# A gated recurrence with a feed-forward layer: plain part of 896 tokens, then eleven full tiles in one stream over both batches

### What does this kernel compute?

```python
# x, f_logit: (2, 6080, 256); lower_bound: (256,); w_in: (256, 2048); w_out: (2048, 256)
sig = 1.0 / (1.0 + np.exp(-f_logit))
f = lower_bound + (1.0 - lower_bound) * sig
i = 1.0 - f
h = 0                                   # one state for each batch and channel
for t in range(S):
    h = f[:, t] * h + i[:, t] * x[:, t]
    y[:, t] = h
x = y.reshape(B * S, D)                 # 12160 tokens
h = x @ w_in
relu6 = np.clip(h + 3.0, 0.0, 6.0)
g = h * relu6 / 6.0
return g @ w_out
```

### Which lines change?

The plain part becomes 896 tokens (384 and 512), and the stream has eleven tiles of 1024 tokens that run through batch 0 and on into batch 1. The sixth has 64 tokens of batch 0 and 960 of batch 1, so that its loads, its first scans and its store are in two pieces. There is one carry in place of one for each batch. The halves of a tile are its first and its last 512 tokens, without interleaving. The rounding of the two first-half operands waits for the first scan alone; the store of y goes by halves. Four gates (two of the head's second piece, two of the first tile) go from VectorE to ScalarE. The order in which the weights are prepared during the head changes on all three engines.

```diff
-    STEPS = -(-S // (2 * N))
-    FIRST_SPAN = S - (STEPS - 1) * 2 * N
-    TILES = STEPS * B - 1
+    TILES = (B * S - N) // (2 * N)
+    PLAIN = B * S - TILES * 2 * N
-    HEAD_N = (FIRST_SPAN - N, N)
+    HEAD_N = (PLAIN - N, N)
...
-        def half_span(t):
-            return FIRST_SPAN // 2 if t == 0 else N
+        def pieces(t, begin=0, end=2 * N):
+
+            tile = PLAIN + t * 2 * N
+            out = []
+            for b in range(B):
+                lo, hi = max(tile + begin, b * S), min(tile + end, (b + 1) * S)
+                if lo < hi:
+                    out.append((b, slice(lo - b * S, hi - b * S), slice(lo - tile, hi - tile)))
+            return out
...
-        def runs(row, h, t):
-            return row[:, 0:2 * half_span(t)].rearrange("p (r h e) -> p r h e", h=2, e=run(t))[:, :, h, :]
+        def half_tokens(h):
+            return slice(h * N, (h + 1) * N)
...
# ScalarE
                 if o == A11_B11:
-                    act.wait_ge(state_ready[0], 2 * (t + 1))
-                elif o in (A12_B21, S4_B22):
+                    act.wait_ge(state_ready[0], 2 * t + 1)
+                elif o == A12_B21:
+                    act.wait_ge(state_ready[1], 2 * t + 1)
...
+            def first_gate(k):
+                act.wait_ge(drive_ready[k], 1)
+                nc.scalar.activation(z_sb[:, k], z_sb[:, k], ACT.Identity, bias=one[:],
+                                     scale=lb_minus_one[:, k:k + 1]).then_inc(gate_ready[k], 1)
...
# VectorE, scan
-                nc.vector.tensor_tensor_scan(x_sb[:, k, at], z_sb[:, k, at], x_sb[:, k, at], before,
-                                             ALU.mult, ALU.add).then_inc(state_ready[k], 1)
+                for b, of, at in pieces(t, h * N, (h + 1) * N):
+                    if of.start == 0:
+                        before = zero[:, k:k + 1]
+                    elif h == FIRST:
+                        before = carry[:, k:k + 1]
+                    else:
+                        before = x_sb[:, k, N - 1:N]
+                    done = nc.vector.tensor_tensor_scan(x_sb[:, k, at], z_sb[:, k, at], x_sb[:, k, at], before,
+                                                        ALU.mult, ALU.add)
+                done.then_inc(state_ready[k], 1)
...
# VectorE, the start of the head
             head_scan(0, 0)
             rest_of_w4(0)
+            head_drive(0, 1)
             head_rest_of_op(0)
-            head_drive(0, 1)
             head_scan(0, 1)
```

More of the change, by code:

```diff
@@ L46, in build @@
     GROUPS = (slice(0, 2), slice(2, 5), slice(5, 8))
-    assert K == 2 and BLOCKS == 8 and FIRST_SPAN % (2 * RUN) == 0 and N < FIRST_SPAN <= 2 * N and STEPS >= 2
+    assert N < PLAIN <= min(S, 2 * N) and all((b * S - PLAIN) % (2 * N) < N for b in range(1, B))
+    assert K == 2 and BLOCKS == 8 and TILES >= 3
     with ExitStack() as ctx:
@@ L158, in build, with loads_through, stores_through @@
         y_copied = [sem(f"y_copied{h}") for h in range(2)]
-        y_stored = sem("y_stored")
+        y_stored = [sem(f"y_stored{h}") for h in range(2)]
         tail_copied = sem("tail_copied")
         y_tail_stored = sem("y_tail_stored")
-        def half_span(t):
-            return FIRST_SPAN // 2 if t == 0 else N
[L166 to L169, removed]
+        def pieces(t, begin=0, end=2 * N):
[6 more added lines that the diff above has]
+            return out
+        def loads_through(t):
+            return 16 * sum(len(pieces(i)) for i in range(t + 1))
+        def stores_through(t, h):
+            return 16 * sum(len(pieces(i, h * N, (h + 1) * N)) for i in range(t + 1))
         def head_tokens(p):
@@ L198, in head_bank, with state_half, source_of, up_result @@
             return (x_ps[:, 0, 0:n], x_ps[:, 1, 0:n], z_ps[:, 0:n], v_ps[:, 0:n])[v % LEAD]
-        def run(t):
-            return RUN if t < TILES - 1 else half_span(t)
-        def runs(row, h, t):
-            return row[:, 0:2 * half_span(t)].rearrange("p (r h e) -> p r h e", h=2, e=run(t))[:, :, h, :]
[L206 to L212, removed]
+        def half_tokens(h):
+            return slice(h * N, (h + 1) * N)
+        def state_half(k, h):
+            return x_sb[:, k, half_tokens(h)]
+        def source_of(o):
             if o == A11_B11:
-                return state_half(0, FIRST, t)
+                return state_half(0, FIRST)
             if o == A12_B21:
-                return state_half(1, FIRST, t)
+                return state_half(1, FIRST)
             if o == S4_B22:
-                return state_half(1, SECOND, t)
-            return packed({S1_T1: t_a, S2_T2: t_b, S3_T3: t_c, A22_T4: t_a}[o], t)
+                return state_half(1, SECOND)
+            return {S1_T1: t_a, S2_T2: t_b, S3_T3: t_c, A22_T4: t_a}[o][:]
         def pair(j):
             return slice(2 * j, 2 * j + 2)
-        def up_result(q, u, n):
+        def up_result(q, u):
             if u == C11:
-                return z_ps[:, 0:n]
+                return z_ps[:]
             if u == C21:
-                return v_ps[:, 0:n]
+                return v_ps[:]
             if u == C12:
-                return x_ps[:, q % 2, 0:n]
-            return h_sb[:, C22, 0:n]
+                return x_ps[:, q % 2]
+            return h_sb[:, C22]
+        def store_last(queue, d, begin, end):
+            (b, of, at), = pieces(TILES - 1, begin, end)
+            queue.dma_start(y[b, :, d, of], y_sb[:, d, at]).then_inc(y_tail_stored, 16)
         block = ctx.enter_context(nc.Block())
@@ L272, in load_next @@
                         sp.wait_ge(state_ready[k], 2 * t)
-                    sp.dma_start(z_sb[:, k, 0:n], tokens_of(z, t)[:, k]).then_inc(z_loaded[k], 16)
+                    for b, of, at in pieces(t):
+                        sp.dma_start(z_sb[:, k, at], z[b, :, k, of]).then_inc(z_loaded[k], 16)
                 for k in range(K):
-                    sp.wait_ge(carry_ready, K * (t + 1) + B * K)
+                    sp.wait_ge(carry_ready, K * (t + 1) + 2 * K)
                     if t == 0:
@@ L287, in load_next @@
                         sp.wait_ge(t4_ready, t)
-                    sp.dma_start(x_sb[:, k, 0:n], tokens_of(x, t)[:, k]).then_inc(x_loaded[k], 16)
+                    for b, of, at in pieces(t):
+                        sp.dma_start(x_sb[:, k, at], x[b, :, k, of]).then_inc(x_loaded[k], 16)
             load_next(0)
@@ L296, in _ @@
                     load_next(t + 2)
-                n = half_span(t)
                 if t < TILES - 1:
-                    sp.wait_ge(y_copied[FIRST], K * (t + 1))
-                    sp.wait_ge(y_copied[SECOND], K * (t + 1))
-                    sp.dma_start(tokens_of(y, t), y_sb[:, :, 0:2 * n]).then_inc(y_stored, 16)
+                    for h in (FIRST, SECOND):
+                        sp.wait_ge(y_copied[h], K * (t + 1))
+                        for b, of, at in pieces(t, h * N, (h + 1) * N):
+                            sp.dma_start(y[b, :, :, of], y_sb[:, :, at]).then_inc(y_stored[h], 16)
                 else:
@@ L304, in _ @@
                         sp.wait_ge(y_copied[SECOND], K * t + d + 1)
-                        sp.dma_start(tokens_of(y, t)[:, d, n:2 * n], y_sb[:, d, n:2 * n]).then_inc(y_tail_stored, 16)
+                        store_last(sp, d, N, 2 * N)
                     sp.wait_ge(y_copied[FIRST], K * t + 1)
-                    sp.dma_start(tokens_of(y, t)[:, 0, 0:n], y_sb[:, 0, 0:n]).then_inc(y_tail_stored, 16)
+                    store_last(sp, 0, 0, N)
                     sp.wait_ge(tail_copied, 1)
-                    sp.dma_start(tokens_of(y, t)[:, 1, 0:n // 2], y_sb[:, 1, 0:n // 2]).then_inc(y_tail_stored, 16)
-            sp.wait_ge(y_stored, 16 * (TILES - 1))
+                    store_last(sp, 1, 0, N // 2)
+            for h in (FIRST, SECOND):
+                sp.wait_ge(y_stored[h], stores_through(TILES - 2, h))
             sp.wait_ge(y_tail_stored, 16 * 5)
@@ L493, in copy_y @@
                 else:
-                    act.wait_ge(y_stored, 16 * t)
-                nc.scalar.copy(runs(y_sb[:, d], h, t), packed(y_ps[:, h, d], t)).then_inc(y_copied[h], 1)
+                    act.wait_ge(y_stored[h], stores_through(t - 1, h))
+                nc.scalar.copy(y_sb[:, d, half_tokens(h)], y_ps[:, h, d]).then_inc(y_copied[h], 1)
             def head_sig(i):
@@ L501, in head_sig, with head_gate @@
                                      scale=-1.0).then_inc(head_sig_ready, 1)
-            def head_gate(k):
-                at = head_tokens(0)
-                act.wait_ge(head_sig_ready, k + 1)
+            def head_gate(p, k):
+                at = head_tokens(p)
                 act.wait_ge(constants_ready, CONSTANTS)
-                nc.scalar.activation(y_sb[:, k, at], z_sb[:, k, at], ACT.Identity, bias=one[:],
+                if p == 0:
+                    act.wait_ge(head_sig_ready, k + 1)
+                    gate = y_sb[:, k, at]
+                else:
+                    act.wait_ge(head_drive_ready, K + k + 1)
```

(121 more changed lines are left out.)

208 lines of the change are left out of this document (88 added, 120 removed).

### Where does the old version spend its time?

One profiled execution on the slowest core, in us unless ns is written; L12 is line 12 of the kernel. 1 busy time (PEld: TensorE's weight loads), 2 busy tenths in 40 slices (PEclk: granted clock), 3 DMA queues, 4 the chain that ended last, 5 costly groups with the idle time before them and its releaser, 6 DMA issues.

```text
span 990.9 us, 13010 instructions
## 1 busy us (share of the span) xinstructions
PE 984.9 (99%) x4372; PEld 819.5 (83%) x4372; DVE 820.4 (83%) x1187; ACT 711.5 (72%) x1211; POOL 201.1 (20%) x141
## 2 busy tenths in 40 slices
PE   9999999999999999999999999999999999999998
PEld 8888888888888888888888888888888888888886
DVE  7998888887888898888788788788878878886765
ACT  7667677777777767777776776776777777677665
POOL 2435122123103013111210401311121130131000
PEclk9999999999999999999999999999999999999999
DMA  7211101101102100110110210101011011000001
GB/s 249 81 61 44 43 22 43 62 23 42 64 1 64 43 22 22 43 64 22 43 64 1 64 43 21 49 16 64 22 43 64 7 58 43 1 1 22 22 1 43
DMA packets 13954, 42.38 MB, mean 43 GB/s; under 512 B 1472, under 2 KB 2496, under 8 KB 13888
## 3 DMA queue, kind: packets, MB, share of 16 engines
q1 hardware_dynamic: 13600, 41.42, 12.4%
q10 hardware_dynamic: 288, 0.13, 0.0%
HBM read 29.10 MB, written 12.45 MB: 42 GB/s over the span
## 4 chain that ended last, share of the span: by engine, by line
PE 98%; DMA 1%; DVE 0%; ACT 0%; issue 0%; SPq 0%
PE y_ps L1009 16%; PE y_ps L1010 16%; PE y_ps L1011 16%; PE x_ps L991 8%; PE x_ps L992 8%; PE x_ps L993 8%; PE v_ps L993 4%; PE v_ps L992 4%; PE v_ps L991 4%; PE z_ps L992 2%; PE z_ps L993 2%; PE z_ps L991 2%; PE x_ps L963 2%; PE y_ps L975 1%; PE y_ps L976 1%; PE y_ps L974 1%
## 5 line engine op out<-in xcount | busy, mean ns | idle before, releaser
L729 DVE TENSOR_TENSOR g_lo<-g,g_hi 128x512 fp32r<-128x512 f32 (+1 forms) x352 | 272.0, 773 | 46.3 <-ACT g_hi L485 44.6
L1009 PE MATMUL y_ps<-g_hi,w_out_hi 128*128 128x512 f32 (+1 forms) x704 | 274.0, 389 | 0.0
L1010 PE MATMUL y_ps<-g_lo,w_out_hi 128*128 128x512 f32 (+1 forms) x704 | 273.2, 388 | 0.0
L1011 PE MATMUL y_ps<-g_hi,w_out_lo 128*128 128x512 f32 (+1 forms) x704 | 273.2, 388 | 0.0
L485 ACT CAST g_hi<-g 128x512 fp32r<-128x512 f32 (+1 forms) x352 | 209.3, 621 | 16.6 <-DVE g L724 16.3
L1009 PEld LDWEIGHTS y_ps<-g_hi,w_out_hi 128*128 128x128 f32 x704 | 132.1, 188 | 29.0 <-ACT y_sb L495 2.3
L1011 PEld LDWEIGHTS y_ps<-g_hi,w_out_lo 128*128 128x128 f32 x704 | 132.1, 188 | 26.7
L1010 PEld LDWEIGHTS y_ps<-g_lo,w_out_hi 128*128 128x128 f32 x704 | 132.2, 188 | 26.5
L476 ACT ACTIVATE g<-z_ps,half 128x512 f32<-128x512 f32 (+1 forms) x88 | 60.4, 687 | 58.0 <-DVE z_ps L707 56.8
L476 ACT ACTIVATE g<-v_ps,half 128x512 f32<-128x512 f32 (+1 forms) x88 | 60.4, 686 | 55.9 <-DVE v_ps L719 55.9
L713 DVE TENSOR_TENSOR h_sb<-v_ps,h_sb 128x512 f32<-128x512 f32 (+1 forms) x88 | 60.6, 689 | 34.7 <-PE v_ps L993 33.4
(11 more groups left out here) (159 smaller groups left out, 1830.6 us busy)
## 6 DMA issues: line engine op xcount, KB each, us to landing
z_sb<-in_z SPq DMA_DIRECT2D x21, 512.0 KB, 3.6
x_sb<-in_x SPq DMA_DIRECT2D x21, 512.0 KB, 4.4
out_y<-y_sb SPq DMA_DIRECT2D x9, 1024.0 KB, 4.2
w_out_raw<-in_w_out SPq DMA_DIRECT2D x8, 256.0 KB, 7.2
w_in_raw<-in_w_in SPq DMA_DIRECT2D x6, 256.0 KB, 6.0
z_sb<-in_z SPq DMA_DIRECT2D x2, 480.0 KB, 4.1
x_sb<-in_x SPq DMA_DIRECT2D x2, 480.0 KB, 4.0
out_y<-y_sb SPq DMA_DIRECT2D x1, 960.0 KB, 4.1
```

Source lines behind the costliest of these rows:

```text
L729: nc.vector.tensor_tensor(g_lo[:, u, 0:n], g[:, u, 0:n], g_hi[:, u, 0:n].bitcast(F32), ALU.subtract).then_inc(g_lo_ready[u], 1)
L1009: nc.tensor.matmul(out, w_out_hi[:, f, at], g_hi[:, u, 0:n], start=opens, stop=False)
L1010: nc.tensor.matmul(out, w_out_hi[:, f, at], g_lo[:, u, 0:n], start=False, stop=False)
L1011: return nc.tensor.matmul(out, w_out_lo[:, f, at], g_hi[:, u, 0:n], start=False, stop=closes)
```

### How long did it take before?

| | |
|---|---|
| median of 3 runs | 993.44 us (992.94 to 993.66) |
| the profiled execution's own time | 992.97 us |
| its span in the profile | 990.9 us |
| TensorE matmul (PE) busy | 984.9 us, 99% |
| TensorE weight load (PEld) busy | 819.5 us, 83% |
| VectorE (DVE) busy | 820.4 us, 83% |
| ScalarE (ACT) busy | 711.5 us, 72% |
| GpSimd (POOL) busy | 201.1 us, 20% |
| chain that ended last | PE 98%, DMA 1% |
| granted TensorE clock | 1.0 throughout |

### Faster or slower?

Run time stayed within half a per cent, down by 0.27%.

| | before | after |
|---|---|---|
| median | 992.91 us (8 runs) | 990.01 us (8 runs, 989.72 to 990.26) |
| ratio after / before | | 0.9973, 95% interval 0.9965 to 0.9982 |
| the profiled execution's own time | 992.97 us | 990.14 us |
| its span | 990.9 us | 988.1 us |
| PE / PEld busy | 984.9 / 819.5 us | 982.1 / 817.8 us |

What follows compares the result with a forecast made beforehand. The prediction took TensorE to bound the kernel: the plain part's win of 2.7 to 3.8 us and the start's 0.3 against the first tile's 3.6 summed to -0.5 to +0.6 us, so 993.6 us, range 991.9 to 995.6.

Steps and rivals of the forecast that it cites:

- The frame: Whole kernel: TensorE bounds it, so time is matmul count times interval; the count stays, only the lengths move.
- a straight line: First plain part: the line through 448, 480 and 512 columns gives 0.187 us at 384, winning 3.8 us.
- The floor: First plain part: weight loads seem to hold intervals at some 0.193 us, so 384 columns win only 2.7 us.
- The first tile pays 3.6 us: First stream tile: 360 matmuls go from 480 to 512 columns, each 0.010 us longer, 3.6 us more.
- The start wins 0.3 us: Before the first matmuls: loads, gates and scans cover 64 tokens fewer, an estimated win of 0.3 us.
- The rest lies off the path: Contiguous halves, split scan and extra small DMAs: they touch engines TensorE doesn't wait for or with room; no size given.
- The four gates only take work from VectorE: Head: moving the four gates takes VectorE work out of it; counted off the path, no size given.
- the way to a slower time is the full VectorE of the head: Head: busy VectorE and new weight order could stall TensorE 2 to 3 us, about 996 us; slower overall: 0.15.

### Why was the prediction wrong?

The prediction was 993.6 us, no change; measured were 990.01, ratio 0.9973. The main cause of the gain is that in the first plain piece a matmul of 384 columns is followed by the next after 0.173 us, where one of 448 took 0.207. With this length alone put back to 448, the rest of the change kept, the kernel took 994.67 us, 0.49% of before's time more than with the change, and in the trace TensorE reached the first tile 4.1 us later. By the traces of before and after, the plain part became 4.8 us shorter and the first tile, with its longer matmuls, 3.1 us longer; the ten tiles behind it gave 0.7 us and the end 0.4.

- *The frame: TensorE sets the time, the number of matmuls stays, 384 against 448 and 512 against 480 columns decide.* Right in the main. TensorE was busy for the whole of 17 to 40 us and of 240 to 500 us, before and after, and the two kernels have as many matmuls. Two things beside the lengths counted as well; they stand in the last two points.
- *384 columns take 0.187 us by a straight line, or 0.193 by a floor that the warm-up shows; the plain part wins 2.7 to 3.8 us.* This step failed, and it is the one that put the sum at no change. The interval measured at 384 columns is 0.173 us. The line went through 448, 480 and 512 columns, whose intervals exceed columns / 2.4 by 20, 17 and 13 ns; below 400 columns the excess is 13 ns again, as a row of matmuls appended behind the kernel showed (0.173 us at 384, 0.160 at 352). A line through three lengths with a shrinking excess is too flat outside of them. The stretch from the seventh step of the plain part to the first tile became 4.76 us shorter. Had the prediction taken columns / 2.4 with the 13 ns of 512 columns, it would have had 0.173 us and, for 192 matmuls, 6.4. Its own sum would then have been 993.44 - 6.4 + 3.6 - 0.3 = 990.3 us, near the measured time, but partly by luck: 42 of the 192 won nothing in the pair of traces, and a wait that it didn't have in the sum went away.
- *The floor.* The prediction read one from the 28 warm-up matmuls of 256 columns at the start of the kernel, 0.193 us each. There is none at this length: in the appended row 256 columns took 0.122 us with a weight load ahead of each matmul, and only from there down does the interval hardly fall any more, with 0.110 us at 128 columns. The warm-up holds two rates: in the trace of before its matmuls start 0.213 us apart up to 5.62 us, and 0.118 apart at its end, so 0.193 is a mean. The 0.213 us are 256 columns at 1.2 GHz, the lower of the clock's two levels, though the granted clock reads 1.00 there. The Trainium skill, "TensorE: Matmul & The Clock Gate", section "Part 1: The HAM clock gate", has the array at 1.2 GHz when a kernel starts; an estimate from it is 256 / 1.2 = 213 ns, and the intervals of the trace agree. So matmuls at the very start are no measure of those behind them. The same page's section "Wait — 56ns, not 53.3ns?" puts the interval of a warm array at columns / 2.4 GHz and about 2.5 ns; these fp32r matmuls with a weight load each took 13 ns on top, and the measurement decides.
- *The first tile pays 3.6 us.* Its stretch paid 3.1: 24 of the matmuls in it belong to the plain part and were 512 long before, which leaves 336 x 0.010 = 3.4, and small waits of before, 0.1 to 0.25 us each, shrank or went. The tile's own last 24 lie in the next stretch.
- *The start wins 0.3 us.* This term had no row behind it, and the traces don't show it. The first matmul of the plain part did come 0.4 us sooner, but the load of the first weights and VectorE's first rest of g hold TensorE until 15.6 us, and at the seventh step, at 16.8 us, both kernels are level. The 42 shorter matmuls ahead of that point (six steps up, one down) win nothing in this pair of traces, so 150 of the 192 count. Traces with the same start differ by 0.4 us there, so a small win remains possible.
- *The rest lies off the path.* Half right. Contiguous halves alone, put into the kernel before, gave 1.0001. But the change also puts ScalarE's copy of a y bank (the part of PSUM that holds the sums of the down products) ahead of another copy, and that alone, in the kernel before, took the time from 992.55 to 991.38 us (ratio 0.9991, interval 0.9982 to 1.0000): gone were eleven waits of TensorE of mostly 0.08 us for that bank, one in a tile, some 0.9 us in all, visible only as an interval of 0.31 us between two starts instead of 0.227. The prediction had read TensorE's share of 100% as no wait at all.
- *The four gates only take work from VectorE, and the way to a slower time is the full VectorE of the head.* The risk was well seen, its answer not: with the four gates back on VectorE the kernel took 991.71 us (ratio 0.9989, where the change has 0.9973), and TensorE waited two times more for VectorE, at 25 and at 65 us, 1.2 us in all. So the gates on ScalarE let that much of the shorter matmuls' gain come through, 1.6 us by the ratios.

The parts don't add up one by one, as the waits of the start swallow part of each. Three things stay open. 448 columns took 0.207 us in some traces and 0.203 in others that run the same instructions there; wider work of the neighbouring engines was tried and isn't it, and the difference is 0.004 x 150 = 0.6 us of the gain in the pair of traces. The stretch from the last matmul to the end is 0.4 us shorter in the trace of after, but with the gates back on VectorE, which changes nothing there, it was as long as before (4.1 us against 4.05 and 3.64), and over all traces it ran from 3.6 to 4.5 us, so this may not be the change's doing. And the new order of the weight preparation and the store of y by halves were never undone alone.

### What carries over to other kernels?

When TensorE is full, cost a new length by columns / clock plus the excess of a steady stretch (here this held within 7 ns from 320 to 512 columns, and not at 128), and distrust a straight line drawn beyond the lengths that were measured, as well as the matmuls of the warm-up. Look at the distance between starts and not at the busy share: a wait shorter than the tail of the matmul ahead leaves PE at 100%. And a faster TensorE needs its feeders relieved in the same stretch, or the gain turns into waits for them.

### What did the runs show of the hardware?

- fp32r matmuls of 128x128 weights, each with its own load, start every columns / 2.4 + 13 ns from 320 to 400 columns and at 512, with 15 to 17 ns on top between 416 and 496. So 448 columns (0.203 or 0.207 us) cost 17 to 19% more than 384 (0.173), for 16.7% more columns, and 512 (0.227) only 10 to 12% more than 448 for 14.3%.
- At 128 columns the interval is 110 ns, 56 above columns / 2.4, and at 256 it is 122. The weight load is listed with 188 ns in the stream and with 0.19 us in these rows too, so this duration is no limit on the rate.
- In the warm-up of the kernel before, the 28 matmuls of 256 columns start 0.213 us apart from 2.00 to 5.62 us and 0.118 apart from 6.03 us on, while the granted clock reads 1.00 for both. The whole warm-up took from 5.11 to 6.26 us in the traces of this case.
- 448 columns have two intervals, 0.203 and 0.207 us; each trace with 448 columns in the first plain piece holds one of them from the seventh step on.
